# Loads of q and k issued one step further ahead of v's load, and one ScalarE copy placed before another in the last slot

## The diff under test

SyncE's loop issues the loads of q and k of pair g+2 in front of v's load of pair g, for g from 1 to 13; before, it issued those of pair g+1 there, for g from 2 to 14. The waits inside the two issuing functions are unchanged. In slot 15 ScalarE copies out the second transpose (`act_q_copy_out(act, l, 1)`) before it writes the extra row and copies the second Fourier block; before, it did so after both. In the other slots ScalarE's order is the same.

```diff
@@ act_slot
         if g == PAIRS - 1:
             act_q_copy(act, b_, 0)
+        act_q_copy_out(act, l, 1)
+        if g == PAIRS - 1:
             act_exrow(act, *f_)
             act_q_copy(act, b_, 1)
-        act_q_copy_out(act, l, 1)
         if f_ is not None and g < PAIRS - 1:
             act_exrow(act, *f_)
@@ block.sync
             for g in range(1, PAIRS):
-                if 1 < g < PAIRS - 1:
-                    sp_qk(sp, g + 1)
+                if g < PAIRS - 2:
+                    sp_qk(sp, g + 2)
                 sp_v(sp, g)
                 if g in (4, 6):
                     sp_w1(sp, g // 2 - 2)
```

## The computation

```python
def phi(x):
    proj = np.einsum('bhsd,df->bhsf', x, w_phi)
    proj = proj - np.max(np.abs(proj), axis=-1, keepdims=True)
    return np.concatenate([np.exp(proj), np.exp(-proj)], axis=-1)
q_p, k_p = (phi(q), phi(k))
kv = np.einsum('bhsf,bhsd->bhfd', k_p, v)
z = np.sum(k_p, axis=2)
num = np.einsum('bhsf,bhfd->bhsd', q_p, kv)
den = np.einsum('bhsf,bhf->bhs', q_p, z)[..., None] + 1e-06
attn = num / den                              # then (B, S, H*D)
u = x + np.real(np.fft.fft(np.fft.fft(x, axis=1), axis=2))
x = u + np.maximum(layernorm(u) @ w_ch1, 0.0) @ w_ch2
out = x + np.maximum(layernorm(x) * g_ln @ w2_ch1, 0.0) @ w2_ch2
```

## The kernel as it stood

| | before |
|---|---|
| device time, median of 3 | 1019.16 us (1019.1 to 1019.36) |
| the profiled execution | 1019.89 us, span 1017.9 us |
| TensorE matmul (PE) busy | 1007.9 us, 99% |
| TensorE weight load (PEld) busy | 934.7 us, 92% |
| VectorE (DVE) busy | 655.5 us, 64% |
| ScalarE (ACT) busy | 591.6 us, 58% |
| GpSimd (POOL) busy | 368.8 us, 36% |
| granted TensorE clock | 1.00 |
| chain that ended last | PE 94%, ACT 2%, DMA 1%, SyncE's queue 1%, DVE 1% |

### Profiler output for the unedited kernel

One profiled execution on the slowest core, in us unless ns is written; L12 is line 12 of the kernel. 1 busy time (PEld: TensorE's weight loads), 2 busy tenths in 40 slices (PEclk: granted clock), 3 DMA queues, 4 the chain that ended last, 5 costly groups with the idle time before them and its releaser, 6 DMA issues.

```text
span 1017.9 us, 17119 instructions
## 1 busy us (share of the span) xinstructions
PE 1007.9 (99%) x6028; PEld 934.7 (92%) x6028; DVE 655.5 (64%) x1156; ACT 591.6 (58%) x1036; POOL 368.8 (36%) x364
## 2 busy tenths in 40 slices
PE   8999999999999999999999999999999999999998
PEld 8999999999998999999999999989989999999997
DVE  5576777788975658556585556756568455674443
ACT  6666576586565555555556566566665566644341
POOL 5622443345054325134442244341363332721210
PEclk9999999999999999999999999999999999999999
DMA  6233122220252322332232322323315323232102
GB/s 158 60 91 91 36 71 53 55 48 12 69 144 79 94 73 68 100 85 71 74 91 76 104 67 75 98 62 94 100 46 156 86 71 102 63 124 84 62 1 62
DMA packets 101314, 80.32 MB, mean 79 GB/s; under 512 B 56944, under 2 KB 81776, under 8 KB 101232
## 3 DMA queue, kind: packets, MB, share of 16 engines
q1 hardware_dynamic: 100992, 78.91, 28.0%
q10 hardware_dynamic: 240, 0.33, 0.1%
HBM read 66.10 MB, written 4.72 MB: 70 GB/s over the span
## 4 chain that ended last, share of the span: by engine, by line
PE 94%; ACT 2%; DMA 1%; SPq 1%; DVE 1%; issue 1%; POOL 0%; DVEq 0%; ACTq 0%; POOLq 0%
PE bank L1186 38%; PE bank L1163 34%; PE bank L407 6%; PE bank L420 4%; PE bank L365 3%; PE bank L390 3%; PE bank L661 2%; PE bank L681 2%; DMA rawqk<-qkT 1%; PE bank L359 1%; PE bank L425 1%; SPq L571 0%; SPq L581 0%; ACT qk_hi L442 0%; DVE xall L548 0%
## 5 line engine op out<-in xcount | busy, mean ns | idle before, releaser
L1186 PE MATMUL bank<-w2op,hid 128*128 128x512 f32 x1728 | 423.2, 390 | 0.0
L1186 PEld LDWEIGHTS bank<-w2op,hid 128*128 128x128 f32 x1728 | 321.6, 188 | 53.4 <-issue 0.3
L1163 PE MATMUL bank<-x_T,w1op 128*128 128x384 f32 x1152 | 208.0, 335 | 0.0
L1163 PEld LDWEIGHTS bank<-x_T,w1op 128*128 128x128 f32 x1152 | 201.1, 188 | 3.9
L1163 PE MATMUL bank<-x_B,w1op 128*128 128x384 f32 x864 | 173.5, 336 | 0.0
L1163 PEld LDWEIGHTS bank<-x_B,w1op 128*128 128x128 f32 x864 | 154.4, 188 | 11.4
L1358 POOL TENSOR_TENSOR w_sums<-st_w 128x256 f32<-128x256 f32 x48 | 49.5, 1031 | 225.0 <-DVE w1op L1394 225.0
L1474 DVE SCALAR_TENSOR_TENSOR hid<-part_s,hid 128x384 fp32r<-128x384 f32 x141 | 98.1, 722 | 37.7 <-ACT hid L1470 37.6
L1326 POOL TENSOR_TENSOR x_sums<-xraw 128x256 f32<-128x256 f32 x30 | 22.3, 765 | 194.4 <-ACT xraw L1278 124.3
L1415 DVE TENSOR_TENSOR w2op<-st_w,w2op 128x1024 fp32r<-128x1024 f32 x48 | 62.7, 1307 | 45.9 <-ACT w2op L1411 45.9
L1470 ACT ACTIVATE hid<-part_s 128x384 fp32r<-128x384 f32 x141 | 73.3, 524 | 31.1 <-DVE part_s L1444 31.1
(11 more groups left out here) (181 smaller groups left out, 1613.9 us busy)
## 6 DMA issues: line engine op xcount, KB each, us to landing
st_w<-w1a SPq DMA_DIRECT2D x24, 512.0 KB, 3.5
st_w<-w2a SPq DMA_DIRECT2D x24, 512.0 KB, 3.8
st_w<-w1b SPq DMA_DIRECT2D x24, 512.0 KB, 3.5
st_w<-w2b SPq DMA_DIRECT2D x24, 512.0 KB, 3.7
v<-v SPq DMA_DIRECT2D x16, 256.0 KB, 3.2
out<-xall SPq DMA_DIRECT2D x16, 256.0 KB, 2.1
rawqk<-qkT SPq DMA_DIRECT2D x14, 288.0 KB, 4.1
rawqk<-qkT SPq DMA_DIRECT2D x14, 256.0 KB, 3.7
```

The lines of the kernel that those rows point to most:

```text
L1163: last = nc.tensor.matmul(dst, w1op[g % 2][:, a, W1OP.index(w), c, :], xop[x][:, b, c, :], start=name in ("M2", "M1", "M7") and k_ == 0, s ...
L1186: last = nc.tensor.matmul(acc[t0 + t][:, :], hid[name, g % 2][:, x, P * t:P * (t + 1)], w2op[g % 2][:, y, j, :], start=first and k_ == 0, ...
```

## Timing with the edit

The edit hardly moved the run time (-0.24%).

| | before | after |
|---|---|---|
| device time, median | 1019.33 us (1018.85 to 1019.85, 15 runs) | 1016.75 us (1016.52 to 1017.41, 15 runs) |
| the profiled execution | 1019.89 us, span 1017.9 us | 1017.14 us, span 1015.1 us |
| ratio | | 0.9976, 95% interval 0.9969 to 0.9983 |
| granted TensorE clock | 1.00 | 1.00 |

The kernel is 2.58 us faster. The page of after: busy times (us, share of the span, instructions) and the chain that ended last.

A forecast was written before the change was run, and what follows sets the result against it. TensorE was taken to bound the kernel; four stops, 0.86 + 0.55 + 0.49 + 0.91 = 2.8 us, carried nearly all through, gave 1016.5 us, 0.26% faster, range 1015.9 to 1017.6 us.

The forecast's parts named there:

- four stops of TensorE: TensorE waits for ScalarE's copy of a transposed block four times, 2.17 us drawn; counted as 2.8 us, nearly all won.
- 0.16 us to each: Each TensorE stop costs about 0.16 us beyond its drawn idle time, since an unhindered group hands over before its drawn end.
- Three stops: TensorE's first three stops, 0.86, 0.55 and 0.49 us, come from q and k issued behind v's load; they should disappear.
- the fourth: Slot 15: the copy TensorE needs stands behind the extra row, which waits 1.11 us for VectorE; moving it ahead wins 0.91 us.
- v is not held up: SyncE's queue: three issues of 1.84 us before v's should be over before v may be loaded, except in slot 1.
- few tenths: Slot 1 alone: v's load arriving late behind q and k would cost a few tenths of a us.
- The strongest way to slower: v's load late for the products in every slot: 12.9 us less 2.8 us, about 1029 us; chance of slower 0.04.
- Giving back in slot 15: VectorE is nearly full in slot 15, so part of the 0.91 us may come back as another wait.
- about 0.2 us later: Slot 15: ScalarE's extra row is delayed about 0.2 us by the copy moved ahead; its followers wait for VectorE anyway.

## Afterwards

### Why the prediction was right

It added up 2.8 us, carried nearly all of it through to 1016.5 us (2.66 us under the 1019.16 us that it started from), and gave a range of 1015.9 to 1017.6; the kernel took 1016.75 us, 2.58 us less than the kernel before.

The main cause is that four stops of TensorE went, of 0.70, 0.39, 0.33 and 0.75 us, each in front of a transpose that waited for ScalarE to copy the one before. TensorE was busy for 99% of the time and lay on the chain, so each stop was paid in full. From the first k'v group to the second, slots 2, 3 and 10 went from 2.64, 2.33 and 2.28 us to 1.73 us each, and slot 15 from 4.24 to 3.29 us: 3.01 us together.

**Each stop costs more than its drawn idle time.** The prediction added 0.16 us to each, because an unhindered group hands over 1.29 us after its start though it is drawn 1.45 us long. It named 0.86, 0.55, 0.49 and 0.91 us. The traces of before and after gave 0.91, 0.60, 0.55 and 0.95 us: about 0.05 us more each, since the four transposes behind a stop also hand over later (0.49 us after their start in slot 2, against 0.44). Adding up the drawn idle times alone (2.17 us) would have been too low.

**Three stops were late loads of q and k, the fourth the extra row.** With only the queue's order changed the kernel took 1.92 us less, with only ScalarE's order 0.90 us less; the prediction had 1.9 and 0.9. With q and k in front of v in slots 1, 2 and 9 alone, the three whose loads made TensorE stop, the kernel took 1016.87 us, so the other ten slots bring nearly nothing, 0.1 us in the medians. With v in front everywhere but a second staging buffer for q and k, it took 1016.76 us. So the order in the queue is only a means; that q and k are there in time is the cause. ScalarE's waits are not the measure: in the version with three slots it still waited 2.4 us for late loads, and TensorE lost 0.55 us by it in the execution that was traced, which was slower than most.

**v is not held up.** The prediction said that the three issues in front of v would be over before v is free, but for slot 1. In slot 2 they ended at 33.2 us and v came free at 34.78. In slot 1 v's load did follow them directly, and its products had no stop: with v's load 2.6 us later still, the stop was 0.18 us. The "few tenths" that slot 1 might cost did not come.

**The strongest way to slower** was v late by 0.92 us in every slot, at about 1029 us (it counted fourteen slots; the loop has thirteen with a load in front of v, which makes 1028 us). It took loads of v held back by some 5 us in thirteen slots to make such a time real, and then the kernel took 1029.8 us in the median. The near match of the two numbers is chance: about 9 us of it are stops, in seven slots only, and the rest is a clock at half speed for some microseconds behind some of them, of which the prediction knew nothing. The one execution without it took 1025.41 us.

**Giving back in slot 15.** The prediction feared that VectorE, nearly full, would take part of 0.91 us back. ScalarE's last exponential there does wait 0.48 us for VectorE now, but TensorE wants its result only later: no new stop of TensorE is behind it. The copy's order alone brought 0.90 us in the medians (interval 0.2 to 1.9 us) and 0.96 us from group to group in the trace. That the extra row would be about 0.2 us later held too: it starts 0.81 us after the first k'v group instead of 0.54.

**The shortfall of 0.24 us** between 2.82 us, the sum of both halves measured singly, and 2.58 us is inside the uncertainty of the three medians. Timed a second time, it was 2.66 us. The two traces account for themselves: from the first k'v products to the end the time fell by 3.15 us, 3.01 of it at the four places, and those first products began 0.35 us later (16.62 us against 16.27), from projections that ran at a slow spacing for longer, so the span fell by 2.8 us. That late start is not of the change's making, since nothing that the change moves runs before 20.8 us. With TensorE's unused first products, which serve to warm it, begun earlier, the median was 1016.61 us and no run was above 1016.78; that the start is what varies from run to run in the kernel after is likely by this, but only two of its executions were traced, and both had the late start.

### What to carry to other kernels

When one engine is busy for 99% of the time, list its few remaining stops, follow each back to what stood in the way, and add to each what a group loses by not handing over to the next; here four rows gave the whole gain to 0.3 us. A load belongs in a queue in front of one that waits for a later event, if its own buffer is free earlier; where a chain of copies stands on a helping engine, what the bounding engine waits for goes before what can wait. Judge a helper's wait by what reaches the bounding engine, and price a stop of TensorE from several executions, since one of 1.41 us cost 1.8 us in some and 5 us in others.

### What the runs showed of the hardware

The four stops of 0.33 to 0.75 us left the granted clock at 1.00. One stop of 1.41 us, by a late load of v in one slot, was followed in the traced execution by about 7 us at 0.50. The mean granted clock (0.997 against 1.000) puts six of ten executions with it, and in these a stop worth 1.8 us cost 5 us; in the other four it did not. With late loads in thirteen slots the mean granted clock was 0.97, 0.95 and 0.96 in the stretches 0 to 100, 100 to 200 and 200 to 290 us, and four executions spread over 12.8 us. In that trace the stops of 1.49, 1.53 and 1.39 us were followed by a stretch at 0.50 and those of 1.40 and 1.36 us were not, with TensorE busy around each; so the length of a stop alone does not decide it. The Trainium skill, page "TensorE: Matmul & The Clock Gate", section "Part 1: The HAM clock gate (the "warmup" mystery)", says that the clock has two levels, that activity releases the higher one, and that the number of slow products at the start varies from run to run; the 0.50 and 1.00 in these stretches and the two spacings of the first projections (0.43 and 0.24 us from pair to pair) agree. What differs at the start was seen only in the products' spacing: the granted clock is given as 1.00 there in either trace.
